# The first feed-forward stage, piece by piece between the steps of a chunked recurrence

**Trace summary.** How to read it: one execution, slowest core, us unless ns; L and a number is a source line. 1 busy time by engine, 2 the same in 40 slices (tenths; PEclk the granted TensorE clock), 3 DMA queues, 4 the chain that set the end, 5 groups by cost and what they waited for, 6 DMA issues and landing times.

```text
span 1675.6 us, 37504 instructions
## 1 busy us (share of the span) xinstructions
PE 1415.2 (84%) x16760; PEld 1295.1 (77%) x16760; DVE 619.1 (37%) x864; ACT 438.1 (26%) x815; POOL 371.0 (22%) x500
## 2 busy tenths in 40 slices
PE   3309485757666688999999999999999999999999
PEld 2209385757666677899889978999999999999998
DVE  8601727354442135312322154333333333333333
ACT  1004132322222335533543352211212121212111
POOL 0276034352607113311331310010101010101000
PEclk9999666676858599999999999999999999999999
DMA  5521726354452530000000110000010000000011
GB/s 157 126 48 33 169 50 179 55 157 76 131 107 82 143 100 20 1 20 20 20 0 1 36 37 1 36 1 35 1 35 1 24 12 4 31 1 35 1 35 60
DMA packets 107871, 87.06 MB, mean 52 GB/s; under 512 B 84672, under 2 KB 87744, under 8 KB 107200
## 3 DMA queue, kind: packets, MB, share of 16 engines
q1 hardware_dynamic: 105504, 76.81, 17.4%
q0 software_dynamic: 2208, 7.87, 1.4%
HBM read 68.91 MB, written 15.73 MB: 51 GB/s over the span
## 4 chain that ended last, share of the span: by engine, by line
PE 74%; DVE 9%; DMA 4%; POOL 4%; SPq 4%; issue 3%; ACT 1%; DVEq 0%; ACTq 0%; POOLq 0%
PE bank L553 30%; PE bank L604 20%; PE bank L581 10%; DVE CI L646 4%; DMA CT<-in_w 2%; POOL LANE L1059 2%; POOL PROD L1057 2%; SPq L1164 2%; PE bank L415 1%; DVE CT L641 1%; PE bank L426 1%; DVE KBT L656 1%; PE bank L504 1%; PE bank L510 1%; PE bank L468 1%
## 5 line engine op out<-in xcount | busy, mean ns | idle before, releaser
L1023 ACT ACTIVATE HH<-bank 128x512 fp32r<-128x512 f32 x192 | 114.8, 598 | 535.0 <-PE bank L553 534.9
L604 PE MATMUL bank<-U_hi,HH 128*128 128x320 f32 x768 | 237.3, 309 | 0.0
L604 PE MATMUL bank<-U_lo,HH 128*128 128x320 f32 x768 | 236.9, 309 | 0.0
L604 PE MATMUL bank<-U_hi,HL 128*128 128x320 f32 x768 | 236.7, 308 | 0.0
L825 DVE SCALAR_TENSOR_TENSOR HL<-bank,HH 128x512 fp32r<-128x512 f32 x192 | 132.7, 692 | 248.3 <-ACT HH L1023 248.3
L347 PE MATMUL bank<-CONST,KBT 104*128 104x104 f32 x192 | 38.9, 384 | 141.9 <-DVE KBT L656 141.9
L803 DVE SCALAR_TENSOR_TENSOR X<-bank,P,X 128x320 f32<-128x320 f32 x168 | 92.6, 551 | 171.4 <-PE bank L604 171.4
L553 PE MATMUL bank<-XC_hi,U_hi 128*128 128x512 f32 x384 | 150.1, 391 | 0.0
L553 PE MATMUL bank<-XC_lo,U_hi 128*128 128x512 f32 x384 | 149.9, 390 | 0.0
L553 PE MATMUL bank<-XC_hi,U_lo 128*128 128x512 f32 x384 | 149.4, 389 | 0.0
L1094 POOL TENSOR_TENSOR GL<-RG,GH 128x512 fp32r<-128x512 f32 x72 | 94.2, 1313 | 239.8 <-DVE RG L767 209.3
(11 more groups left out here) (130 smaller groups left out, 3266.5 us busy)
## 6 DMA issues: line engine op xcount, KB each, us to landing
KBT<-in_kb SPq DMA_DIRECT2D x24, 416.0 KB
RV<-in_rv SPq DMA_DIRECT2D x24, 416.0 KB
VU<-in_vn SPq DMA_DIRECT2D x24, 320.0 KB
RAW<-in_w SPq DMA_DIRECT2D x8, 768.0 KB, 4.2
RAW<-in_w SPq DMA_DIRECT2D x8, 640.0 KB, 5.5
CT<-in_w SPq DMA_DIRECT2D x24, 211.2 KB
AT<-in_a SPq DMA_DIRECT2D x24, 208.0 KB
x_scratch<-YT SPq DMA_DIRECT2D x96, 40.0 KB
```

Of the source, the lines that this page charges most:

```text
L604: t = pe.matmul(bank[i][:, 0:DM], g[:, f, cols], wt[:, f, :], start=f == 0 and j == 0, stop=f == NU - 1 and j == 2)
L1023: act.activation(HH[step % 2][:, f, :], bank[i][:, :], ACT.Relu).then_inc(hh_c, 1)
```

**Starting point.**

| | before |
|---|---|
| time, median of 3 | 1674.63 us (1674.02 to 1675.04) |
| the profiled execution | 1677.5 us, its span 1675.6 us |
| TensorE busy | 1415.2 us, 84% of the span |
| VectorE, ScalarE, GpSimd busy | 37%, 26%, 22% |
| moved by the DMA queues | 87.06 MB, 107871 packets, 84672 of them under 512 B |
| first solve matmuls of the recurrence | between 140 and 160 us |
| last down matmul of the first feed-forward stage | between 960 and 970 us |

**Computes.**

```python
def _attn_ref(r, k, v, w, a, b):          # each 4 x 8 x 768 x 40
    B, H, S, D = r.shape
    state = np.zeros((B, H, D, D), dtype=np.float32)
    y = np.zeros_like(r)
    for t in range(S):
        ...
        y[:, :, t] = np.einsum('bhd,bhde->bhe', rt, state)
        Sa = np.einsum('bhde,bhe->bhd', state, at)
        state_decay = state * wt[:, :, None, :] - np.einsum('bhd,bhe->bhde', Sa, bt)
        state = state_decay + np.einsum('bhd,bhe->bhde', vt, kt)
    return y

def _moe_ref(x, w_in, w_out):             # x: 3072 x 320, d_ff 2048
    r = np.maximum(x @ w_in, 0.0)
    return (r * r) @ w_out

def _moe2_ref(x, domain_probs, w1, w2):   # 4 experts, F 1024
    p = domain_probs / (domain_probs.sum(-1, keepdims=True) + 1e-09)
    for e in range(4):
        out += p[:, e:e + 1] * (np.maximum(x @ w1[e], 0.0) @ w2[e])
    return out
```

**Modification.** The recurrence now goes through 12 stages, one for each span and duo of batches, with one duo in a stage. The first feed-forward stage is cut into 48 units (6 blocks of tokens, each with 8 units of 256 hidden columns), each of two up pieces (8 matmuls of 512 columns) and two down pieces (12 matmuls of 320 columns). Between the 16 steps of a stage `fill()` first issues what takes the previous piece out of its bank and then one more piece; 154 of the 196 slots lie in stages 2 to 11 and 42 behind the last stage, and the block of a span begins 6 steps into the stages of the next span. The weights of the first feed-forward stage are split once at the start, stored to device memory, and streamed from there unit by unit into two buffers of 128 x 2 x 1408 elements; down products are summed on VectorE in `XA` and go through device memory. The banks are parted, four for the recurrence and four for the pieces. GpSimd inverts one duo at a time, with the rows of a block dealt to two halves of the partitions, in 8 parts between the steps. In the second feed-forward stage the turning of the first three blocks moves ahead of it, into the tail of the pieces.

```diff
...
+NJ = 2 * NS
+UB_F = 256
+UC_F = 512
...
+        R = sb(sa, "R", [128, 2, NP * D])
+        wb_dram = nc.dram_tensor("w_split_scratch", [UNITS, 128, 2, UB_N], F32).ap()
+        UB = [sb(sbm, f"UB{i}", [128, 2, UB_N], F32R) for i in range(2)]
+        XA = sb(sbm, "XA", [128, NB, DM])
+        GH = [sb(sbm, f"GH{i}", [128, 2, BT], F32R) for i in range(2)]
...
+        LAG = 6
+        CHUNKS_INV = [(1, 5), (5, 9), (9, 13), (13, 17), (17, 21), (21, 25), (25, 28), (28, 31)]
...
-            prepare(0, 0)
-            invert(0)
-            prepare(1, 0)
-            invert(1)
-            back(0)
-            corners(0)
-            for span in range(NS):
-                last = span + 1 == NS
-                if last:
-                    begin_b()
-                def beside(i):
-                    if last and i < 6:
-                        split_w_in(i)
-                    if last and i == 6:
-                        split_x(0)
-                chain(span, span + 2, beside)
-                if not last:
-                    back(span + 1)
-                    if span + 2 < NS:
-                        prepare(span + 2, 2)
-                        invert(span + 2)
-                    corners(span + 1)
...
+            made = 0
+            def evict(i):
+                g, k = divmod(i, 4)
+                if k < 2 and g < NG:
+                    square(g, k)
+                elif k >= 2 and g:
+                    gather(g - 1, k - 2)
+            def issue(i):
+                g, k = divmod(i, 4)
+                if k < 2 and g < NG:
+                    up(g, k)
+                elif k >= 2 and g:
+                    down(g - 1, k - 2)
+                if k == 3 and g:
+                    stream(g + 1)
+            def fill():
+                nonlocal made
+                if made:
+                    evict(made - 1)
+                issue(made)
+                made += 1
+            def prepare(j):
+                for x in range(2):
+                    scan(j, x)
+                    reciprocal(j, x, 0)
+                    reciprocal(j, x, 1)
+                    scale(j, x)
+                    turn_kb(j, x)
+                    scores(j, x)
+            def stage(j):
+                ahead = j + 2 < NJ
+                following = j + 1 < NJ
+                step = 0
+                def between():
+                    nonlocal step
+                    if (j == 2 and step >= LAG) or j > 2:
+                        fill()
+                    if following and 1 <= step <= 8:
+                        invert(j + 1, step - 1)
+                    if following and step == 8:
+                        save(j + 1)
+                    step += 1
+                if ahead:
+                    load_first(j + 2)
+                if following:
+                    load_last(j + 1)
+                    lanes(j + 1)
+                if j >= 2 and j % 2 == 0:
+                    load_x(j // 2 - 1)
+                right_sides(j, 0)
+                between()
+                solve(j, 0)
+                between()
+                update(j, 0)
+                between()
+                if ahead:
+                    scan(j + 2, 0)
+                    reciprocal(j + 2, 0, 0)
+                attend(j, 0)
+                between()
+                if ahead:
+                    reciprocal(j + 2, 0, 1)
+                output(j, 0)
+                if j >= 2 and j % 2 == 0:
+                    split_x(j // 2 - 1)
+                between()
+                if ahead:
+                    scale(j + 2, 0)
+                    turn_kb(j + 2, 0)
+                between()
+                right_sides(j, 1)
+                between()
+                if ahead:
+                    scan(j + 2, 1)
+                    reciprocal(j + 2, 1, 0)
+                    scores(j + 2, 0)
+                between()
+                solve(j, 1)
+                between()
+                if ahead:
+                    reciprocal(j + 2, 1, 1)
+                update(j, 1)
+                between()
+                if ahead:
+                    scale(j + 2, 1)
+                    turn_kb(j + 2, 1)
+                between()
+                attend(j, 1)
+                between()
+                if ahead:
+                    scores(j + 2, 1)
+                if following:
+                    bring(j + 1)
+                between()
+                output(j, 1)
+                between()
+                if following:
+                    corner_first(j + 1)
+                between()
+                if following:
+                    corner_last(j + 1)
+                between()
+            load_first(0)
+            load_first(1)
+            load_last(0)
+            load_raw(0)
+            load_raw(1)
+            prepare(0)
+            lanes(0)
+            prepare(1)
+            for part in range(8):
+                invert(0, part)
+            for g in range(UNITS):
+                presplit(g)
+            save(0)
+            bring(0)
+            corner_first(0)
+            corner_last(0)
+            stream(0)
+            stream(1)
+            for j in range(NJ):
+                stage(j)
+            end_a()
+            load_x(NS - 1)
+            unit_first()
+            split_x(NS - 1)
+            while made < 4 * NG + 4:
+                if made % 4 == 0 and made // 4 - (NG - UNITS) in (1, 3, 5):
+                    turn_x2((made // 4 - (NG - UNITS)) // 2)
+                fill()
+            evict(made - 1)
...
+            banks_a, banks_b, banks_c = Banks(0, 4), Banks(4, 4), Banks(0, 8)
...
+            def up(g, f):
+                blk, at = g // UNITS, 2 * g + f
+                i = take(banks_b)
+                if f == 0:
+                    pe.wait_ge(ub_loaded[g % 2], 16 * (g // 2 + 1))
+                    if g % UNITS == 0:
+                        pe.wait_ge(xb_lo, blk + 1)
+                up_bank(i, UB[g % 2], UB_F, f, XB_hi[blk % 2], XB_lo[blk % 2], XB_tail[blk % 2],
+                        slice(0, BT)).then_inc(up_b, 1)
+                banks_b.free[i] = gf_b, at + 1
...
+            def down(g, two):
+                for tt in (2 * two, 2 * two + 1):
+                    i = take(banks_b)
+                    if tt == 0:
+                        pe.wait_ge(gh_b, 2 * g + 2)
+                        pe.wait_ge(gl_b, 2 * g + 2)
+                    down_bank(i, UB[g % 2], UB_F, GH[g % 2], GL[g % 2],
+                              slice(tt * 128, (tt + 1) * 128)).then_inc(down_b, 1)
+                    banks_b.free[i] = acc_b, 4 * g + tt + 1
...
+            def presplit(g):
+                dve.wait_ge(wb_hi, g + 1)
+                dve.tensor_tensor(UB[g % 2][:, 1, :], RAWB[g % 2][:, :], UB[g % 2][:, 0, :].bitcast(F32),
+                                  ALU.subtract).then_inc(wb_lo, 1)
...
+            def square(g, f):
+                at = 2 * g + f
+                i = banks_b.take()
+                dve.wait_ge(rl_b, at + 1)
+                if at >= 2:
+                    dve.wait_ge(gl_b, at - 1)
+                dve.scalar_tensor_tensor(out=GF[f][:, :], in0=bank[i][:, :], scalar=0.0, in1=RL[f][:, :], op0=ALU.max,
+                                         op1=ALU.mult).then_inc(gf_b, 1)
...
+            def gather(g, two):
+                blk, u = g // UNITS, g % UNITS
+                for tt in (2 * two, 2 * two + 1):
+                    i = banks_b.take()
+                    dve.wait_ge(down_b, 4 * g + tt + 1)
+                    if u == 0:
+                        if blk and tt == 0:
+                            dve.wait_ge(x2_stored, 16 * blk)
+                        dve.tensor_copy(XA[:, tt, :], bank[i][:, 0:DM]).then_inc(acc_b, 1)
+                    else:
+                        dve.wait_ge(acc_b, 4 * (g - 1) + tt + 1)
+                        dve.tensor_tensor(XA[:, tt, :], bank[i][:, 0:DM], XA[:, tt, :], ALU.add).then_inc(acc_b, 1)
...
+            def square(g, f):
+                at = 2 * g + f
+                i = banks_b.take()
+                act.wait_ge(up_b, at + 1)
+                if at >= 2:
+                    act.wait_ge(gf_b, at - 1)
+                act.activation(RL[f][:, :], bank[i][:, :], ACT.Relu).then_inc(rl_b, 1)
+                if g == 0 and f == 0:
+                    act.wait_ge(wb_lo, UNITS)
+                if g >= 2 and f == 0:
+                    act.wait_ge(down_b, 4 * (g - 1))
+                act.wait_ge(rl_b, at + 1)
+                act.activation(GH[g % 2][:, f, :], RL[f][:, :], ACT.Square).then_inc(gh_b, 1)
...
+            def invert(j, part):
+                if part == 0:
+                    pool.wait_ge(rows_own, 2 * j + 2)
+                for r in range(*CHUNKS_INV[part]):
+                    n_s, n_t = (r + 1) // 2, HALF - 1 - r
+                    if n_t == 0:
+                        continue
+                    prod = PROD[:, 0:n_s * n_t].rearrange("p (s t) -> p s t", t=n_t)
```

(216 more changed lines are left out.)

1131 lines of the change are left out of this document (425 added, 706 removed).

**Predicted.** Stages with pieces were bound by TensorE's work plus late weight loads and the inverse's way back, those without by the inverse; 110 + 130 + 820 + 136 + 695 = 1891 us, shaded to 1870, range 1740 to 1980.

**Effect.** The edit cost 31.1% of the run time.

The kernel took 2194.5 us (2189.4 to 2204.5) against 1674.8 us (1674.0 to 1676.4) before: ratio 1.3108, 95% interval 1.3061 to 1.3156. It is slower by 520 us; the prediction had 195 us of that. The profiled execution has a span of 2187.5 us.

A forecast was written before the change was run, and what follows sets the result against it.

The forecast's parts named there:

- the ten stages with pieces: Stages mixing recurrence steps with first feed-forward pieces: 82 us each, 820 us in all.
- the floor: TensorE's work per duo and span: 27 us of recurrence plus 29 us of pieces, 56 us; expected to be missed.
- the inverse's way back: Return of GpSimd's inverse after an 8.1 us store, on a queue shared with weight loads: 6 us more per stage.
- The stall for the weights: In stages with pieces, the next piece waits for each unit's late load: some 5 us per unit, 20 us per stage.
- The clock: TensorE's granted clock, 0.71 in the recurrence before, should rise; with overlapping waits this shaded 1891 to 1870 us.
- The two stages without pieces: Two recurrence stages without pieces, bound by the inverse and its way back: 65 us each, 130 us together.
- The tail and the start: Tail: 42 pieces and ten loads that nothing covers, 136 us; start, with weights split and stored meanwhile: 110 us.
- The second feed-forward stage: Last part of the kernel, with three blocks turned early: 695 us, against 710 before.
- The strongest way to the other side: In stages with pieces, the steps' own waits let loads land: stages of 56 us, about 1540 us; faster had chance 0.14.

**Why the prediction was right in direction and wrong in size.**

The prediction said slower, 1870 us in a range of 1740 to 1980. The changed kernel took 2194.5 us against 1674.8, 520 us more.

The main cause of the measured outcome is that TensorE waits for transfers that are asked for late: the weights of each unit, and the blocks to be inverted. With every load kept, the weights of a unit loaded in two parts, each asked for as soon as its part of the buffer is free, and the load of the blocks moved ahead of ten other loads, the kernel took 1845.3 us: 349 of the 520 us came back. With the load of the blocks moved alone it took 2104.0 us; with the weights loaded only for the first two units, 1863.3; with these two together, 1750.0, so that 444 of the 520 us were gone, 95 of them with the bytes.

- *The step that failed: the ten stages with pieces.* The prediction priced them at 82 us each: 56 us of TensorE's work as the floor, 20 us of stall for weights, 6 us for the inverse's way back. They took 1008 us together (277 to 1285), 110 us each where they are full. The two waits in the sum were nearly right: 22 us for weights and 5 us for the returned inverse. What failed is that the floor was taken too low and every other wait was put at nothing. TensorE was busy for 66 us, 10 more than the floor. The solve waited 8 us behind the late load of the blocks, and TensorE waited 7 us for k and b that VectorE scales; before, this second wait had been TensorE's largest in the recurrence, 98.8 of its 151 idle us. With the later weights left out and the blocks' load first, a full stage still took 74 us, where the prediction without its stall for weights would have 62.
- *The stall for the weights.* The prediction said that a unit's 1408 KB can only be asked for when the second down piece of the unit before last has ended, that the very next piece needs them, and that this costs 5 us per unit, 20 us per stage. The mechanism was right and the wait nearly so: 242 us in 38 waits, about 6 us each. What was not in the sum is the clock behind each wait. The up piece that follows ran its 8 matmuls in 3.5 us, the next one in 2.04 us: some 6 us per stage of four units. With the later loads left out a full stage fell from 110 to 83 us, 27 us. That it is mostly the moment and not the bytes was shown by loading the weights in two parts: with the blocks' load first and all bytes loaded, the kernel took 1845.3 us, against 2104.0 with whole loads.
- *The clock.* The prediction shaded its sum by 21 us because waits overlap and the clock should rise. It did not rise enough to help: the recurrence had 0.71 before, the full stages 0.76 after. With both waits taken away the clock was 0.88, and TensorE's busy time in a stage fell from 66 to 419/7 = 60 us, against the floor of 56. The Trainium skill, TensorE: Matmul & The Clock Gate, section HAM oscillation, describes this loop: a wait for the next tile's transfer puts the engine back to the low clock, and each tile then starts cold. The trace agrees: 3.5 us for the piece behind the wait and 2.04 us for the next, see the rows at the end.
- *The load that the prediction missed.* The load of the blocks for the next inverse is issued behind about 3 MB of loads for the coming stages and took 16.4 us for 256 KB. The prediction looked at the store of the inverse and its way back, not at this load. ScalarE's copy of those blocks stands ahead of its copy of the current right sides, so the solve waited 100 us over the span. With the load issued first this wait fell to 7 us and the time by 90 us; TensorE's wait for the weights rose by 12 us. The Trainium skill, DMA: Bandwidth & Descriptors, section Two DMAs through the same engine are not ordered, says that within one queue of one DMA engine descriptors start in order, though they overlap. The runs agree: the same 256 KB landed after 16.4 us behind the ten loads and after 7.5 us ahead of them, and after 4.0 us where the weights were also gone.
- *The two stages without pieces* were right, 65 us predicted and 67 and 70 measured, but in part by luck: with the blocks' load first they took 58 us each, so a wait that was not priced is in the measured time.
- *The tail and the start.* Predicted 136 us for the 42 pieces behind the last stage, 76 us of work and 60 us for loads; measured 200. TensorE was busy there for 117 us and waited 38 us for weights, less than priced; three waits for the blocks that are turned for the second stage, 23 us together, were not in the sum. The start took 140 us instead of 110; the first solve waited there too for the blocks' load, 19.5 us, and with that load first it came at 126 us. The second feed-forward stage was nearly right: 695 predicted, 702 measured.
- *The strongest way to the other side* was that the steps' own waits would cover the loads, stages run at 56 us and the time be about 1540 us (the prediction's own terms add up to 110 + 130 + 560 + 76 + 695 = 1571). Without any wait for weights, and hardly one for blocks, stages still took 74 us, and the kernel 1750.0 us, 4.6% above the one before. Setting pieces between the steps pays all the same: with all pieces behind the recurrence the kernel took 2376.9 us, 182 more than the change. It is bought with one duo per stage, and the recurrence alone then ends near 900 us instead of 612.

What stays open is the last 78 us, from 1672.4 (the kernel before, timed beside these runs) to 1750.0. A stage of 74 us holds 60 us of TensorE's work, and in most of the rest TensorE waits 7.4 us for the scaled k and b of the stage two ahead and 5.2 us for the return of the inverse through memory. The first of these has the form of the blocks' copy: work for a later stage stands in TensorE's order ahead of the current stage's steps. No run moved it, and bringing two duos back into a stage was not tried.

**What to carry to other kernels.**

With two buffers of which both are in use until the very moment when one is needed again, double buffering hides nothing: write down for each buffer when it comes free and when it is needed next, and split the buffer where one part comes free earlier. When transfers share a queue, issue first what the chain needs next, and look at what stands behind it in each engine's order; a copy for the next stage ahead of one for this stage makes the whole core wait for a load that nobody needs yet. Before work is put into the gaps of a chain, measure the chain alone in its new form: here it had grown from 39 us per duo and span (472/12) to 67, about 12 of them waits in front of the solve behind the late load. That is some 336 us over twelve stages, and setting pieces into the gaps gave back 182.

**What the runs showed of the hardware.**

The granted clock falls at a single wait for weights. In the change, the wait for one unit's weights in stage 7, the up piece after it, and the second up piece (windows: us, busy us of PE and PEld, granted clock, DMA share, GB/s; busy times are those of the up pieces' line alone):

```profile
846.30:852.60 6.30, 0.00 (x0) 0.00 (x0) 0.98 0.62 229
852.70:856.10 3.40, 3.40 (x8) 2.40 (x8) 0.56 0.00 0
857.30:859.20 1.90, 1.90 (x8) 1.29 (x8) 1.00 0.05 13
```

In the first window TensorE ran small matmuls of the recurrence up to 848.2 us and then none for 4.4 us; the mean granted clock was 0.83 in the 10 us before it. The 8 matmuls of the up piece then ran at a mean of 0.56, so nearly all of them at the lower of the two levels, 1.2 GHz, and the next up piece, with as many, at 2.4 GHz. And a recurrence with TensorE busy 256 of 469 us, as with all pieces behind it, was granted 0.55, while the same recurrence with pieces in its gaps and neither of the two waits was granted 0.88.
